# Linear attention ahead of two MLP stages: the state's product with q in quarter arrays, without a block-diagonal copy of the state

## The chip, the cores and the metric

One core of one Trainium2 chip runs the whole program in one launch. The time is device microseconds of an execution; the kernel before takes 1095.89 us (median of 3 runs, 1095.53 to 1095.96).

## The reference

Three stages follow each other. The attention is a recurrence over 768 tokens, for 4 batches and 8 heads of 64 dimensions:

```
state = gamma[h] * state + outer(k[t], v[t])        # 64 x 64 per head
y[t]  = scale * (q[t] @ state)
```

Its output, 3072 tokens by 512, goes through an MLP with a rational activation, g = P(h) / (Q(h) + 1e-6), with h = x @ w_in (512 to 2048) and g @ w_out (2048 to 512). Then a router picks one of 8 experts for each token, and each expert is relu(x @ w1) @ w2 (512 to 1024 to 512), scaled by the gate. All is float32; the large products are made as three products of a high and a low part (hi*hi, hi*lo, lo*hi).

## The kernel before, in words

The attention is computed in chunks of 128 tokens, 24 of them (4 batches of 6), four chunks to a group of 512 tokens, six groups. Group g's rational MLP runs over 16 tiles f of 128 hidden columns. Each engine has its own instruction list, written by hand, and semaphores between them.

TensorE (`pe`) does for tile f: `mm1(g, f + 3)` (12 products of 512 columns into `bank_h`) and `mm2(g, f)` (12 products of 512 columns into the four `acc` banks). Between them stand slots, two for each f. In the slots of group g the attention of group g + 1 is made: for chunk c, slot 6c+3 holds `scores` and slot 6c+5 holds `output`; the router of group g - 1 has slots 6c+1 and 6c+2. So the 24 chunks fall into 4 in the opening, 4 in the first group's slots and 16 in the loop over groups 1 to 4; the last group has none.

A chunk goes like this. `scores` (L490) makes k^T q for each head, 64 rows of the array at a time, heads of odd index in the lower rows; the two halves write to two PSUM banks. VectorE's `mask` (L1042) copies them out as `probs`. `output` first makes the chunk's own k^T v (L503, the update, 64 columns of the array at a time), then v times `probs` (L508, into the other bank, also 64 columns at a time), then adds the old state's product with q (L512): `state_bd` holds the states of two heads as the two diagonal blocks of a 128x128 array, so four products of 128x128 by 128 columns do the eight heads. Each of these float32 products shows in the trace as two matmul records.

On VectorE, `update_state` (slot 6c+5) adds the update to the state, times `keep` (0 at the start of a batch, else 1), and multiplies by the decay; it waits for `update_ready` (k^T v done) and for `bd_ready` (the old state is copied). `copy_x1` (slot 6c+6) waits for `y_ready` and copies y, times `ydecay`, to `x1_raw` as one instruction of 512 columns. On ScalarE, `place_state` (slot 6c+3, and four times in the opening) copies the state into the two diagonal blocks of `state_bd` with two instructions, times `keep`; `state_bd`'s other blocks are zeroed once. ScalarE then casts `x1_raw` to the high part `x1_hi` and VectorE subtracts for `x1_lo` (`split_x1`, at f = 12), which `mm1` of the next group needs at f = 13 (the copy to `x1_hi` also waits until the group's own `mm1` is done with it).

In the opening ScalarE's list is: `place_state` of chunks 0, 1, 2, the split of the first piece of w_in (`split_win(0)`), the cast of x1's chunk 0, `split_win(1)`, `place_state(0, 3)`, chunk 1, `split_win(2)`, `split_win(3)`, chunks 2 and 3. VectorE's is: mask 0, mask 1, then for each chunk the update, the copy and the mask of chunk c + 2, with `split_win_low(2)` ahead of the update of chunk 3. In the first group ScalarE has, in f = 1, 4, 7, 10, a `place_state` ahead of the split of a piece of w_in or w_out, whose low part VectorE makes next.

SyncE loads the next chunk when `y_ready` says that the last one is used. GpSimd (`pool`) scales v, and does four of the element-wise steps of each tile f.

Of the kernel before, what the change touches and what calls it, by code (L numbers as in the profile page):

```python
# [25 lines left out]
P = 128  # L26
# [7 lines left out]

CONST = {}
CONST_COLS = 0
for _name, _cols in (("causal", 128), ("vdecay", 8), ("chunkdecay", 4), ("keep", 24), ("ident", 128),
                     ("before", 128), ("ones", 128), ("iota128", 128), ("iota32", 32),
                     ("tokenid", 24), ("expert", 8), ("blockfirst", 24)):
    CONST[_name] = (CONST_COLS, CONST_COLS + _cols)  # L40
    CONST_COLS += _cols
# [5 lines left out]
def at(i, per, k):  # L47

    return i * per + k


def opened(count):

    return count + 1


def rational_moe_kernel(nc, H, D, heads, w_in, w_out, rat_a, rat_b, modality, w_gate, mod_bias, w1, w2, const, out):
# [6 lines left out]
    PAIRS = H // 2  # L64
# [15 lines left out]
    with ctx:  # L80
# [5 lines left out]
        def loop_sem(name):  # L86

            looped.append(sem(name))
            return looped[-1]

        def sb(name, shape, dt=F32, stack=ctx):
            return stack.enter_context(nc.sbuf_tensor(name, shape, dt))
# [35 lines left out]

        tile_rows = sb("tile_rows", [P, GC, DM], F32, early)
        state = sb("state", [P, PAIRS, D], F32, early)  # L130
        state_bd = sb("state_bd", [P, PAIRS, P], F32, early)
        ydecay = sb("ydecay", [P, YDECAY_COLS], F32, early)
        probs = sb("probs", [P, 2, PAIRS, P], F32, early)
        work = sb("work", [P, 12, 512], F32, early)
# [72 lines left out]
        state_added = loop_sem("state_added")  # L207
        scores_ready = loop_sem("scores_ready")
        probs_ready = loop_sem("probs_ready")
        update_ready = loop_sem("update_ready")  # L210
        state_ready = loop_sem("state_ready")
        bd_ready = loop_sem("bd_ready")
        y_ready = loop_sem("y_ready")
        x1_hi_ready = loop_sem("x1_hi_ready")
        x1_lo_ready = loop_sem("x1_lo_ready")
# [260 lines left out]
        def _(pe):  # L476
            def scores(g, c):
# [13 lines left out]
                                             start=True, stop=True)  # L491
                t.then_inc(scores_ready, 1)

            def output(g, c):

                k, v = by_head(g, c, K_), by_head(g, c, V_)
                qT, probs = transposed(g, c, QT), probs_of(g, c)
                bank = banks_of(g, c)
                pe.wait_ge(probs_ready, opened(at(g, 2 * GC, 2 * c + 2)))
                pe.wait_ge(v_scaled, opened(at(g, GC, c + 1)))  # L500
                for p in range(PAIRS):
                    for o in range(2):
                        t = nc.tensor.matmul(bank[0][o * D:(o + 1) * D, p * D:(p + 1) * D],  # L503
                                             k[:, 2 * p + o, :], v[:, 2 * p + o, :], start=True, stop=True)
                t.then_inc(update_ready, 1)
                for p in range(PAIRS):
                    for o in range(2):
                        nc.tensor.matmul(bank[1][o * D:(o + 1) * D, p * P:(p + 1) * P], v[:, 2 * p + o, :],  # L508
                                         probs[:, o, p, :], start=(p == 0), stop=False, skip_group_check=True)
                pe.wait_ge(bd_ready, opened(at(g, 2 * GC, 2 * c + 2)))  # L510
                for p in range(PAIRS):
                    t = nc.tensor.matmul(bank[1][:, p * P:(p + 1) * P], state_bd[:, p, :], qT[:, p, :], start=False,  # L512
                                         stop=(p == PAIRS - 1), skip_group_check=True)
                t.then_inc(y_ready, 1)


# [204 lines left out]
        def _(act):  # L721
# [5 lines left out]
                act.wait_ge(wout_in[i], 16)  # L727
                nc.scalar.copy(wout_pieces[i][2], wout_pieces[i][1]).then_inc(wout_hi_done, 1)

            def place_state(g, c):  # L730

                act.wait_ge(state_ready, opened(at(g, GC, c)))
                act.wait_ge(y_ready, opened(at(g, GC, c)))
                for o in range(2):
                    r = slice(o * D, (o + 1) * D)
                    nc.scalar.activation(state_bd[r, :, o * D:(o + 1) * D], state[r], ACT.Copy,
                                         scale=C("keep", r)[:, bass.ds(at(g, GC, c), 1)]).then_inc(bd_ready, 1)

            def split_x1(g, chunks=range(GC)):
                act.wait_ge(x1_copied, opened(at(g, GC, chunks[-1] + 1)))  # L740
                if not (isinstance(g, int) and g == 0):
# [56 lines left out]
            def nothing(g, c):  # L798
                pass

            act.wait_ge(zeroed, 2)
            act.wait_ge(const_in, 16)
            place_state(0, 0)
            place_state(0, 1)
            place_state(0, 2)
            split_win(0)
            split_x1(0, [0])
            split_win(1)
            place_state(0, 3)
            split_x1(0, [1])  # L810
            split_win(2)
            split_win(3)
# [12 lines left out]

            def group(g, first=False, last=False):
                router = None if first else (copy_x2T, nothing)
                attention = None if last else (place_state, nothing, nothing)
                if not first:
                    copy_sums(g - 1)  # L830
                for f in range(FT):
                    slots(2 * f, g, router, attention)
                    tile(numerator, f + LAG - 1, g, last)
                    tile(high, f + 1, g, last)
                    slots(2 * f + 1, g, router, attention)
                    if first and f < WCH // 2:
                        split_win(WCH // 2 + f)
                    if first and wout_piece_at(f) is not None:
                        split_wout(wout_piece_at(f))
                    if f + LAG == FT - 1 and not last:  # L840
                        split_x1(g + 1)
                    tile(denominator, f + LAG, g, last)
# [181 lines left out]
        @block.vector  # L1024
        def _(dve):
            nc.vector.memset(state[:], 0.0).then_inc(zeroed, 1)
            nc.vector.memset(state_bd[:], 0.0).then_inc(zeroed, 1)
            dve.wait_ge(zeroed, 2)
            dve.wait_ge(const_in, 16)
            decay = C("chunkdecay").unsqueeze(2).to_broadcast([P, PAIRS, D])  # L1030
            causal = C("causal").unsqueeze(1).to_broadcast([P, PAIRS, P])
# [11 lines left out]
                                            causal, ALU.mult).then_inc(probs_ready, 1)  # L1043

            def update_state(g, c):
                dve.wait_ge(update_ready, opened(at(g, GC, c + 1)))
                dve.wait_ge(bd_ready, opened(at(g, 2 * GC, 2 * c + 2)))
                nc.vector.scalar_tensor_tensor(state[:], state[:], C("keep")[:, bass.ds(at(g, GC, c), 1)],
                                               banks_of(g, c)[0][:, 0:PAIRS * D].rearrange("d (p e) -> d p e", p=PAIRS),
                                               ALU.mult, ALU.add).then_inc(state_added, 1)  # L1050
                dve.wait_ge(state_added, opened(at(g, GC, c + 1)))
                nc.vector.tensor_tensor(state[:], state[:], decay, ALU.mult).then_inc(state_ready, 1)

            def copy_x1(g, c):
                dve.wait_ge(y_ready, opened(at(g, GC, c + 1)))
                if not (isinstance(g, int) and g < 2):
                    dve.wait_ge(x2_stored, opened(16 * at(g - 2, GC, GC)))
                    dve.wait_ge(x2_transposed, opened(at(g - 2, GC, c + 1)))
                nc.vector.tensor_tensor(x1_raw[:, c], banks_of(g, c)[1][:].rearrange("d (p t) -> d p t", p=PAIRS),  # L1059
                                        ydecay[:].rearrange("d (p t) -> d p t", p=PAIRS), ALU.mult).then_inc(x1_copied, 1)  # L1060

            def split_x1(g):
                for c in range(GC):
# [255 lines left out]
def shape_constants(heads, head_dim, seq, tiles, experts):  # L1319

    import numpy as np

    gamma = 1.0 - 2.0 ** (-5.0 - np.arange(heads))
    scale = 1.0 / np.sqrt(head_dim)
    t = np.arange(P)
    c = np.zeros((P, CONST_COLS + YDECAY_COLS), np.float32)

    def put(name, values):
        a, b = CONST[name]
        c[:, a:b] = np.asarray(values).reshape(-1, b - a)  # L1330


    put("causal", t[:, None] <= t[None, :])
    put("vdecay", gamma[None, :] ** -(t[:, None] + 1.0))
    put("chunkdecay", np.repeat(gamma.reshape(heads // 2, 2).T, head_dim, axis=0) ** float(P))
    put("keep", np.arange(tiles) % (seq // P) != 0)
    put("ident", np.eye(P))
    put("before", t[:, None] < t[None, :])
    put("ones", np.ones(P))
    put("iota128", t)  # L1340
    put("iota32", np.arange(32))
    put("tokenid", t[:, None] + P * np.arange(tiles)[None, :] - 4096.0)
    put("expert", np.arange(experts) - float(experts))
    put("blockfirst", P * np.arange(24))
    of_rows = np.repeat(gamma.reshape(heads // 2, 2).T, head_dim, axis=0)
    c[:, CONST_COLS:] = (of_rows[:, :, None] ** (t + 1.0) * scale).reshape(P, YDECAY_COLS)
    return c


def laid_out(q, k, v):  # L1350

    import numpy as np

    b, h, s, d = q.shape
    chunks = s // P
    by_dim = [x.reshape(b, h // 2, 2, chunks, P, d).transpose(0, 3, 2, 5, 1, 4).reshape(b, chunks, P, 512) for x in (q, k)]
    by_token = [x.reshape(b, h, chunks, P, d).transpose(0, 2, 3, 1, 4).reshape(b, chunks, P, 512) for x in (k, v)]
    return np.ascontiguousarray(np.stack(by_dim + by_token, axis=3))

# [22 lines left out]
```

## Time and profile before

| what | value |
|---|---|
| median of 3 runs | 1095.89 us |
| the profiled execution, its own time | 1096.08 us |
| its span | 1094.3 us, 19183 instructions |
| busy TensorE, weight loads | 1037.0 us (95%), 855.3 us |
| busy VectorE, GpSimd, ScalarE | 706.6, 686.7, 560.5 us |
| chain that ended last: TensorE, VectorE, issue, ScalarE | 83%, 9%, 3%, 2% |
| matmul records of scores / update / v times probs / state times q | 384 / 384 / 384 / 192 |

Times are from the span's start. Weight loads (PEld) run beside matmuls (PE). A matmul's end in the profile is modelled and includes its way through the array; the distance between starts is what a matmul costs in a stream.

### The profile page before, as it was taken

To read this page: it belongs to the slowest core of one execution; us is meant where nothing else is said; L and a number is where in the kernel's file an instruction comes from. 1 tells how busy PE (TensorE), PEld (TensorE's weight loads), DVE (VectorE), ACT (ScalarE), POOL (GpSimd) and SP (SyncE) were. 2 spreads that over 40 slices of the span, in tenths; PEclk is the share of its full clock that TensorE was granted. 3 is DMA by queue.
4 is the path that set the end of the run, shared out by engine and by line. 5 is a ranking of instruction groups with operands and counts; after the bars stand their busy time and mean duration, and the time that the engine had idled before them with its cause. 6 is when DMAs were issued, how large, how long until landed. Compare 5 with 4: busy or idle time off the path is not lost.

```text
span 1094.3 us, 19183 instructions
## 1 busy us (share of the span) xinstructions
PE 1037.0 (95%) x5733; PEld 855.3 (78%) x5734; DVE 706.6 (65%) x722; ACT 560.5 (51%) x898; POOL 686.7 (63%) x505
## 2 busy tenths in 40 slices
PE   6889989999999999999999999569999999999995
PEld 5668868888888888888888887558888888888884
DVE  4899997778877887787778776753424335244221
ACT  3666667556755665566557766223424324234211
POOL 3679878878987898779877998423424233244121
PEclk9889989999999999999999999679999999999998
DMA  9411201111111111111111004335415052450100
GB/s 341 185 40 40 77 9 70 40 39 56 60 38 38 63 52 38 41 68 44 38 38 38 1 1 154 116 109 193 162 54 193 26 192 73 157 192 29 39 28 16
DMA packets 29815, 87.18 MB, mean 80 GB/s; under 512 B 4300, under 2 KB 4428, under 8 KB 27216
## 3 DMA queue, kind: packets, MB, share of 16 engines
q1 hardware_dynamic: 21440, 67.82, 17.5%
q0 software_dynamic: 4880, 12.59, 3.4%
q10 hardware_dynamic: 3456, 6.29, 1.5%
q8 instruction: 19, 0.31, 0.1%
q14 instruction: 20, 0.16, 0.1%
HBM read 76.20 MB, written 13.89 MB: 82 GB/s over the span
## 4 chain that ended last, share of the span: by engine, by line
PE 83%; DVE 9%; issue 3%; ACT 2%; POOL 1%; DMA 1%; ACTq 0%; SPq 0%; DVEq 0%; POOLq 0%
PE bank L535 21%; PE bank L668 15%; PE bank L690 15%; PE bank L545 14%; PE bank L549 7%; DVE work L1074 4%; PE bank L677 2%; PE bank L490 2%; PE bank L512 2%; PE bank L508 2%; PE bank L574 1%; PE bank L652 1%; DVE work L1084 1%; PE bank L503 1%; PE bank L564 1%
## 5 line engine op out<-in xcount | busy, mean ns | idle before, releaser
L1074 DVE RECIPROCAL work<-work 128x256 f32<-128x256 f32 x192 | 328.6, 1732 | 44.1 <-POOL work L929 44.1
L929 POOL TENSOR_TENSOR work<-work 128x512 f32<-128x512 f32 x96 | 139.6, 1454 | 85.6 <-ACT work L757 85.5
L545 PE MATMUL bank<-wout_hi,g_hi 128*128 128x512 f32 x384 | 156.5, 408 | 1.0 <-issue 1.0
L545 PE MATMUL bank<-wout_lo,g_hi 128*128 128x512 f32 x384 | 151.1, 394 | 0.0
L989 POOL DMA_INDIRECT out<-e_y_sb,slot_token x29 | 29.7, 1023 | 193.0 <-ACT e_y_sb L881 191.8
L937 POOL TENSOR_TENSOR work<-work 128x512 f32<-128x512 f32 x96 | 132.4, 1379 | 7.5
L934 POOL TENSOR_TENSOR work<-work 128x512 f32<-128x512 f32 x96 | 130.4, 1358 | 8.7 <-ACT work L765 7.1
L941 POOL TENSOR_TENSOR g_lo<-work,g_hi 128x512 fp32r<-128x512 f32 x96 | 127.4, 1327 | 10.6 <-ACT g_hi L772 10.6
L772 ACT CAST g_hi<-work 128x512 fp32r<-128x512 f32 x96 | 59.9, 624 | 132.4 <-DVE work L1084 105.1
L668 PE MATMUL bank<-w_parts,x_hi 128*128 x464 | 123.2, 398 | 2.9 <-DVE x_lo L1270 2.9
L690 PE MATMUL bank<-w_parts,h_hi 128*128 x464 | 118.2, 397 | 2.2 <-DVE h_lo L1277 2.2
L1277 DVE TENSOR_TENSOR h_lo<-bank,h_hi 128x512 fp32r<-128x512 f32 x58 | 37.4, 686 | 125.6 <-ACT h_hi L865 125.6
L535 PE MATMUL bank<-x_hi,win_hi 128*128 128x512 f32 x384 | 107.9, 403 | 8.2 <-ACT x_hi L744 7.7
L1084 DVE TENSOR_TENSOR work<-work 128x512 f32<-128x512 f32 x96 | 106.7, 1112 | 7.0 <-POOL work L937 3.7
L535 PE MATMUL bank<-x_hi,win_lo 128*128 128x512 f32 x384 | 104.5, 395 | 0.0
L535 PE MATMUL bank<-x_lo,win_hi 128*128 128x512 f32 x384 | 104.5, 394 | 0.0
L549 PE MATMUL bank<-wout_hi,g_lo 128*128 128x512 f32 x384 | 103.8, 392 | 0.1
L668 PEld LDWEIGHTS bank<-w_parts,x_hi 128*128 128x128 f32 x464 | 85.6, 189 | 19.7 <-issue 3.5
L690 PEld LDWEIGHTS bank<-w_parts,h_hi 128*128 128x128 f32 x464 | 85.0, 188 | 19.0 <-issue 2.4
L364 POOL TENSOR_TENSOR w_parts<-raw,w_parts 128x1024 f32 (+1 forms) x27 | 71.6, 2667 | 40.7 <-ACT w_parts L357 40.7
L535 PEld LDWEIGHTS bank<-x_hi,win_hi 128*128 128x128 f32 x384 | 71.4, 191 | 23.9 <-DVE tile_rows L1059 4.2
L860 ACT CAST x_hi<-bank 128x512 fp32r<-128x512 f32 x31 | 18.2, 586 | 138.7 <-PE bank L652 137.7
(149 smaller groups left out, 1800.5 us busy)
## 6 DMA issues: line engine op xcount, KB each, us to landing
raw<-in_moe_w SPq DMA_DIRECT2D x16, 2048.0 KB, 9.1
att<-in_heads SPq DMA_DIRECT2D x20, 1024.0 KB, 4.8
x_scratch<-tile_rows ACTq DMA_DIRECT2D x24, 256.0 KB, 2.2
win_raw<-in_moe_w_in SPq DMA_DIRECT2D x8, 512.0 KB, 11.4
wout_raw<-in_moe_w_out SPq DMA_DIRECT2D x8, 512.0 KB, 13.9
first_att<-in_heads SPq DMA_DIRECT2D x6, 512.0 KB, 8.6
att<-in_heads SPq DMA_DIRECT2D x2, 512.0 KB, 5.2
rows<-x_scratch,slot_token POOLq DMA_INDIRECT x32, 3.4
```

Source lines behind the costliest of these rows:

```text
L364: eng.tensor_tensor(lo, raw, hi.bitcast(F32), ALU.subtract).then_inc(lo_done, 1)
L535: t = nc.tensor.matmul(bank_h[f % 2][:], wt[:, kk, fs], xt[:, kk, :], start=(n == 0 and kk == 0), stop=(n == 2 and kk == KT - 1))
L545: nc.tensor.matmul(acc[c][:], g_hi[:, f % 2, c * P:(c + 1) * P], wt[:, f, :], start=(f == 0 and n == 0), stop=False)
L549: t = nc.tensor.matmul(acc[c][:], g_lo[:, f % 2, c * P:(c + 1) * P], wout_hi[:, f, :], start=False, stop=(f == FT - 1))
L668: t = nc.tensor.matmul(bank_eh[half][:], x, w, start=(n == 0), stop=(n == len(terms) - 1))
L690: t = nc.tensor.matmul(bank_out[:], h, w, start=(n == 0), stop=(n == len(terms) - 1))
L929: nc.gpsimd.tensor_tensor(h_den[:, s], h_den[:, s], h_q2[:, s], ALU.add).then_inc(den_ready, 1)
L934: nc.gpsimd.tensor_tensor(h_p23[:, s], h_p23[:, s], h_sq[:, s], ALU.mult).then_inc(pool_step, 1)
L937: nc.gpsimd.tensor_tensor(num, num, h_p23[:, s], ALU.add).then_inc(pool_done, 1)
L941: nc.gpsimd.tensor_tensor(g_lo[:, f % 2], h_num[:, f % 4], g_hi[:, f % 2].bitcast(F32), ALU.subtract).then_inc(g_lo_ready, 1)
L1074: nc.vector.reciprocal(den, den).then_inc(recip_done, 1)
L1084: nc.vector.tensor_tensor(num, num, den, ALU.mult).then_inc(g_ready, 1)
```

## The change

`place_state`, `state_bd`, `bd_ready` and `update_ready` are gone. The eight heads are laid out so that rows 0 to 63 hold heads 0 to 3 and rows 64 to 127 hold heads 4 to 7 (`laid_out`, `chunkdecay`). The product of state and q is made of eight products of 64x64 by 128 columns, from `state` itself; of four that follow each other, two read the upper rows and two the lower, two write the upper half of the output and two the lower, and the two row halves write to two banks. y therefore lies in the left half of two banks, the update in the right half of the first. The copy of y is two instructions of 256 columns. The update waits for `y_ready`. The zero at a new batch moves from the update to the decay after the last chunk of a batch (`keepnext`).

```diff
             def output(g, c):
...
+                if not isinstance(g, int):
+                    wait_state(g, c)
                 pe.wait_ge(probs_ready, opened(at(g, 2 * GC, 2 * c + 2)))
                 pe.wait_ge(v_scaled, opened(at(g, GC, c + 1)))
-                for p in range(PAIRS):
+                for j in range(PAIRS):
                     for o in range(2):
-                        t = nc.tensor.matmul(bank[0][o * D:(o + 1) * D, p * D:(p + 1) * D],
-                                             k[:, 2 * p + o, :], v[:, 2 * p + o, :], start=True, stop=True)
-                t.then_inc(update_ready, 1)
-                for p in range(PAIRS):
+                        h = o * PAIRS + j
+                        nc.tensor.matmul(bank[0][o * D:(o + 1) * D, 2 * P + j * D:2 * P + (j + 1) * D],
+                                         k[:, h, :], v[:, h, :], start=True, stop=True)
+                for o in range(2):
+                    for j in range(PAIRS):
+                        nc.tensor.matmul(y_of(bank, o, j), v[:, o * PAIRS + j, :], probs[:, o, j, :],
+                                         start=(j < 2), stop=False, skip_group_check=True)
+                if isinstance(g, int):
+                    wait_state(g, c)
+                for n in range(PAIRS // 2):
                     for o in range(2):
-                        nc.tensor.matmul(bank[1][o * D:(o + 1) * D, p * P:(p + 1) * P], v[:, 2 * p + o, :],
-                                         probs[:, o, p, :], start=(p == 0), stop=False, skip_group_check=True)
-                pe.wait_ge(bd_ready, opened(at(g, 2 * GC, 2 * c + 2)))
-                for p in range(PAIRS):
-                    t = nc.tensor.matmul(bank[1][:, p * P:(p + 1) * P], state_bd[:, p, :], qT[:, p, :], start=False,
-                                         stop=(p == PAIRS - 1), skip_group_check=True)
+                        r = slice(o * D, (o + 1) * D)
+                        for j in (2 * n, 2 * n + 1):
+                            t = nc.tensor.matmul(y_of(bank, o, j), state[r, j, :], qT[r, j, :], start=False,
+                                                 stop=(n == PAIRS // 2 - 1), skip_group_check=True)
                 t.then_inc(y_ready, 1)
...
+            def y_of(bank, o, j):
+                half = j % 2
+                return bank[o][half * D:(half + 1) * D, j // 2 * P:(j // 2 + 1) * P]
+            def wait_state(g, c):
+                if isinstance(g, int) and g == 0 and c == 0:
+                    pe.wait_ge(zeroed, 1)
+                else:
+                    pe.wait_ge(state_ready, opened(at(g, GC, c)))
...
-            act.wait_ge(zeroed, 2)
-            act.wait_ge(const_in, 16)
-            place_state(0, 0)
-            place_state(0, 1)
-            place_state(0, 2)
             split_win(0)
             split_x1(0, [0])
             split_win(1)
-            place_state(0, 3)
...
-                attention = None if last else (place_state, nothing, nothing)
+                attention = None
...
             def update_state(g, c):
-                dve.wait_ge(update_ready, opened(at(g, GC, c + 1)))
-                dve.wait_ge(bd_ready, opened(at(g, 2 * GC, 2 * c + 2)))
-                nc.vector.scalar_tensor_tensor(state[:], state[:], C("keep")[:, bass.ds(at(g, GC, c), 1)],
-                                               banks_of(g, c)[0][:, 0:PAIRS * D].rearrange("d (p e) -> d p e", p=PAIRS),
-                                               ALU.mult, ALU.add).then_inc(state_added, 1)
+                dve.wait_ge(y_ready, opened(at(g, GC, c + 1)))
+                nc.vector.tensor_tensor(state[:], state[:],
+                                        banks_of(g, c)[0][:, 2 * P:].rearrange("d (p e) -> d p e", p=PAIRS),
+                                        ALU.add).then_inc(state_added, 1)
                 dve.wait_ge(state_added, opened(at(g, GC, c + 1)))
-                nc.vector.tensor_tensor(state[:], state[:], decay, ALU.mult).then_inc(state_ready, 1)
+                nc.vector.scalar_tensor_tensor(state[:], state[:], C("keepnext")[:, bass.ds(at(g, GC, c), 1)], decay,
+                                               ALU.mult, ALU.mult).then_inc(state_ready, 1)
...
-                nc.vector.tensor_tensor(x1_raw[:, c], banks_of(g, c)[1][:].rearrange("d (p t) -> d p t", p=PAIRS),
-                                        ydecay[:].rearrange("d (p t) -> d p t", p=PAIRS), ALU.mult).then_inc(x1_copied, 1)
+                for o in range(2):
+                    t = nc.vector.tensor_tensor(x1_raw[:, c, 2 * o:2 * o + 2],
+                                                banks_of(g, c)[o][:, 0:2 * P].rearrange("d (p t) -> d p t", p=2),
+                                                ydecay[:, o * 2 * P:(o + 1) * 2 * P].rearrange("d (p t) -> d p t", p=2),
+                                                ALU.mult)
+                t.then_inc(x1_copied, 1)
...
-    by_dim = [x.reshape(b, h // 2, 2, chunks, P, d).transpose(0, 3, 2, 5, 1, 4).reshape(b, chunks, P, 512) for x in (q, k)]
+    by_dim = [x.reshape(b, 2, h // 2, chunks, P, d).transpose(0, 3, 1, 5, 2, 4).reshape(b, chunks, P, 512) for x in (q, k)]
```

## Rows read from the trace of the kernel before

**Rows 1.** The page: busy us, share of the span, instructions.

```profile
PE 1037.0 (95%) x5733; PEld 855.3 (78%) x5734; DVE 706.6 (65%) x722; ACT 560.5 (51%) x898; POOL 686.7 (63%) x505
```

**Rows 2.** Busy time by stage: length; PE, PEld, DVE, ACT, POOL; PEclk, DMA.

```profile
0.00:45.00 45.00, 32.47 (x272) 26.71 (x273) 26.51 (x35) 21.22 (x34) 16.40 (x16) 0.92 0.86 320
45.00:164.00 119.00, 109.23 (x607) 88.18 (x608) 112.57 (x93) 77.18 (x124) 98.70 (x71) 0.94 0.10 37
164.00:273.00 109.00, 109.00 (x658) 89.35 (x657) 85.42 (x76) 69.51 (x116) 89.46 (x69) 1.00 0.14 50
```

**Rows 3.** The same stages, state times q (L512) alone: length; PE, PEld.

```profile
0.00:45.00 45.00, 5.07 (x32) 4.30 (x32) 0.92 0.86 320
45.00:164.00 119.00, 5.55 (x32) 4.69 (x32) 0.94 0.10 37
164.00:273.00 109.00, 4.63 (x32) 3.87 (x32) 1.00 0.14 50
```

**Rows 4.** The chain of waits, 20 to 142 us: start, us, what.

```profile
22.07 2.09 DVE state L1052
...
24.19 0.51 ACT state_bd L736
...
25.87 0.96 ACT win_hi L724
...
28.92 0.61 DVE tile_rows L1059
...
56.13 0.49 ACT state_bd L736
...
101.14 0.51 ACT state_bd L736
...
139.13 0.61 DVE tile_rows L1059
```

**Rows 5.** Timeline of PE around a group's last output: start, us, what.

```profile
352.12 0.69 PE L503 MATMUL bank<-att 128*64 128x64 f32 x16
352.63 1.05 PE L508 MATMUL bank<-probs,att 128*64 128x128 f32 x16
353.61 1.16 PE L512 MATMUL bank<-att,state_bd 128*128 128x128 f32 x8
354.52 0.48 PE L545 MATMUL bank<-wout_hi,g_hi 128*128 128x512 f32 x1
354.84 0.39 PE L545 MATMUL bank<-wout_lo,g_hi 128*128 128x512 f32 x1
```

**Rows 6.** Timeline of PE, narrow windows: the last pairs of L508 and L490.

```profile
353.40 0.28 PE L508 MATMUL bank<-probs,att 128*64 128x128 f32 x2
...
346.21 0.28 PE L490 MATMUL bank<-att 64*128 64x128 f32 x2
346.42 0.50 PE L545 MATMUL bank<-wout_hi,g_hi 128*128 128x512 f32 x1
346.75 0.39 PE L545 MATMUL bank<-wout_lo,g_hi 128*128 128x512 f32 x1
```

**Rows 7.** Timeline of DVE and ACT, a group's last chunk, with idle time before.

```profile
353.05 0.48 DVE L1048 SCALAR_TENSOR_TENSOR state<-state,cst,bank 128x256 f32<-128x256 f32 x1 [0.78 <-PE bank L503]
353.56 0.42 DVE L1052 TENSOR_TENSOR state<-state,cst 128x256 f32<-128x256 f32 x1
...
357.18 0.68 DVE L1059 TENSOR_TENSOR tile_rows<-bank,ydecay 128x512 f32<-128x512 f32 x1
...
360.96 0.69 DVE L1066 TENSOR_TENSOR x_lo<-tile_rows,x_hi 128x512 fp32r<-128x512 f32 x1 [1.44 <-ACT x_hi L744]
...
360.31 2.18 ACT L744 CAST x_hi<-tile_rows 128x512 fp32r<-128x512 f32 x4 [2.06 <-PE bank L535]
```

**Rows 8.** Groups of instructions by line: busy us, mean ns, idle before.

```profile
L1059 DVE TENSOR_TENSOR tile_rows<-bank,ydecay 128x512 f32<-128x512 f32 x24 | 16.3, 680 | 2.6 <-PE bank L512 2.6
L1048 DVE SCALAR_TENSOR_TENSOR state<-state,cst,bank 128x256 f32<-128x256 f32 x24 | 11.0, 457 | 9.4 <-PE bank L503 9.4
```

More of the change, by code:

```diff
@@ L36 @@
 CONST_COLS = 0
-for _name, _cols in (("causal", 128), ("vdecay", 8), ("chunkdecay", 4), ("keep", 24), ("ident", 128),
+for _name, _cols in (("causal", 128), ("vdecay", 8), ("chunkdecay", 4), ("keepnext", 24), ("ident", 128),
                      ("before", 128), ("ones", 128), ("iota128", 128), ("iota32", 32),
@@ L130, in rational_moe_kernel @@
         state = sb("state", [P, PAIRS, D], F32, early)
-        state_bd = sb("state_bd", [P, PAIRS, P], F32, early)
         ydecay = sb("ydecay", [P, YDECAY_COLS], F32, early)
@@ L209, in rational_moe_kernel @@
         probs_ready = loop_sem("probs_ready")
-        update_ready = loop_sem("update_ready")
         state_ready = loop_sem("state_ready")
-        bd_ready = loop_sem("bd_ready")
         y_ready = loop_sem("y_ready")
@@ L728, in split_wout @@
                 nc.scalar.copy(wout_pieces[i][2], wout_pieces[i][1]).then_inc(wout_hi_done, 1)
[L730 to L737, printed above, removed]
             def split_x1(g, chunks=range(GC)):
@@ L1026, in _ @@
             nc.vector.memset(state[:], 0.0).then_inc(zeroed, 1)
-            nc.vector.memset(state_bd[:], 0.0).then_inc(zeroed, 1)
-            dve.wait_ge(zeroed, 2)
+            dve.wait_ge(zeroed, 1)
             dve.wait_ge(const_in, 16)
@@ L1334, in shape_constants @@
     put("vdecay", gamma[None, :] ** -(t[:, None] + 1.0))
-    put("chunkdecay", np.repeat(gamma.reshape(heads // 2, 2).T, head_dim, axis=0) ** float(P))
-    put("keep", np.arange(tiles) % (seq // P) != 0)
+    put("chunkdecay", np.repeat(gamma.reshape(2, heads // 2), head_dim, axis=0) ** float(P))
+    put("keepnext", np.arange(1, tiles + 1) % (seq // P) != 0)
     put("ident", np.eye(P))
```

## The prediction

> **What bounds the kernel now.** I read the busy shares first: TensorE is busy 1037.0 of the span, the next engine 706.6 [rows 1]. An average over stages says little, so the second view is the busy time by stage [rows 2]. In the loop (164 to 273 us and the stages after it) PE is busy in 109.00 us of 109.00, with the clock at its full 2.4 GHz, and VectorE (DVE) in 85.4: there every microsecond taken from PE's list is a microsecond of the program, and other engines matter only if they come late. The opening and the first group are another kernel: PE is busy 32.47 of 45 and 109.23 of 119, DVE 112.57 of 119. So the third view is the chain of waits through these stages. From 22 to 142 us it runs over DVE, with pieces of ScalarE (ACT) and GpSimd, and the copies of the state to `state_bd` are on it: at 24.19, 56.13 and 101.14 (each with a second of the same length behind it) [rows 4]. The change therefore has two prices to work out: PE's time in 16 chunks of the loop, and links of the chain in 8 chunks before it.
>
> **PE's list, per chunk.** Scores, update and v times probs keep their sizes. Four products of 128x128 become eight of 64x64; each float32 product is two records in either form, so 8 records become 16 (the loop's stages show 32 records each, 8 for each of four chunks [rows 3]).
>
> What does a record cost? v times probs uses half of the columns: its 16 records start in pairs, the first at 352.63 and the last pair at 353.40, so seven rounds take 0.77 us, 0.11 a round, two records in each [rows 5, 6]. Scores, with half of the rows, ends in such a pair too [rows 6]. State times q starts at 353.61 and the next product, `mm2`, at 354.52: 0.91 us for 8 records, again 0.11 each [rows 5]. So a record of 128 columns takes 0.11 us and two in different halves of the array share it, whether the halves are of rows or of columns. No row shows four quarters at once. Bounds: four share a round (4 rounds), or two do (8), or none do (16). I take 4 rounds: row halves and column halves each run side by side in the trace, and the quarters differ in one or the other.
>
> A change of form costs something. Between the last pair of v times probs and the first record of state times q lie 0.21 us instead of 0.11; the same 0.21 lies between scores and `mm2`, whose second record then comes 0.33 after the first, with the full array's first weights not yet there [rows 6]. For 64 columns the first weights cost less: the update's 16 records of 64 columns would take 8 rounds of 0.055, 0.44, and take 0.51, so 0.07 [rows 5]. State times q and `mm2` have one form today, afterwards two: one more change.
>
> Before, from the first record of state times q to the second of `mm2`: 354.84 - 353.61 = 1.23 us. After: 0.07 + 4 x 0.11 + 0.10 + 0.33 = 0.94. Each chunk saves 0.29 us, 16 chunks 4.6 us.
>
> The added `wait_state` ahead of the loop's output costs nothing: `scores` of the same chunk waited for the same count. No DMA is moved; SyncE's load of the next chunk hangs on `y_ready`, which comes about 0.5 us earlier, and GpSimd's list is untouched.
>
> **A rule that speaks against it.** The update's 16 records start within 0.51 us, 0.032 each, and 16 quarter records in 4 rounds need one each 0.028 [rows 5]. The Trainium skill (TensorE: Matmul & The Clock Gate, section "Wait — 56ns, not 53.3ns?") says that with decoding in hardware switched off the sequencer spends about 62 ns on each matmul. By that the 16 records would take 0.99 us, no less than today, and the total, as an estimate, would be 1097.6. The update's rows contradict it on this chip. The same page (section "Measured speedup vs the span model") gives 3.07 for four row tiles, not 4. By that the quarters would take 5.2 rounds, and the total would be an estimate of 1090.9; no row here decides that.
>
> **DVE in the loop.** The update now waits for `y_ready`. In a group's last chunk it starts at 353.05, 0.24 after the update's records end (352.12 + 0.69), having idled 0.78 for them [rows 5, 7]. The end of y was 353.61 + 1.16 = 354.77; with the last round starting 0.48 earlier it is 354.29, plus 0.24: 354.53. So DVE starts this 1.48 us later. Behind it in DVE's queue stand the second reciprocal and the multiply of a tile, then the copy of y, then the split of x1. The copy itself becomes two of 256 columns: a 256-column instruction that reads a bank takes 0.457 and one without 0.42, two of 0.45 less 0.680 are +0.22 [rows 7, 8]. The copy thus ends at 357.86 + 1.70 = 359.56. ACT's cast to `x1_hi` starts at 360.31 on a release by PE, 0.29 earlier afterwards: 360.02 [rows 7]. The margin is 0.46 us and nothing stalls. DVE also idles 1.44 before the split of x1, which absorbs most of the rest [rows 7]. Per group the cost is four times 1.70 at most, 6.8 us, out of 109 - 85.4 = 23.6 us of idle time [rows 2]. So nothing; without that cover it costs what a rival below says. Update and decay swap their forms (0.457 and 0.42) and sum to the same.
>
> **The opening and the first group.** ACT's two copies for chunk 3 begin at 24.19, when DVE's decay ends (22.07 + 2.09), and hold the casts of w_in behind them; DVE waits for the cast that ends at 26.83 and finishes y's last copy at 28.92 + 0.61 = 29.53 [rows 4]. After, the casts run as their pieces land, and from 24.16 DVE's own list is next late: the copy of chunk 2 (0.90), then the low part of w_in, the update and the decay, which took 28.92 - 26.83 = 2.09 [rows 4], then the last copy (0.90), together 3.9, so 28.1: 1.4 us earlier. The bounds are wide: that decay takes 2.09 where one in the loop takes 0.42 [rows 4, 7]. If it is met by nothing it gains 1.7 more; if the decay of the chunk before is stretched so instead, 2.0 are lost. I take 1.4.
>
> In the first group two pairs of state copies lie on the chain, 2 x 0.50 each, ahead of a cast that DVE waits for [rows 4]: their removal gives 2.0. Four copies of y lie there, of which the last is shown (139.13): 4 x 0.22 = 0.9 is lost. That PE saves its share there too is worth nothing, since the chain goes over DVE. Sum before the loop: 1.4 + 2.0 - 0.9 = 2.5 us.
>
> **Sum.** 4.6 + 2.5 = 7.1 us off the profiled execution's 1096.08: 1089.0. That execution lies 0.2 above the median of 1095.89, so I forecast 1088.8.
>
> **Rivals.**
> 1. Five rounds instead of four, because the two records of a product must follow each other and two pairs overlap by only one round. For it: no row shows four at once. Each chunk saves 0.18, the loop 2.9: 1090.5.
> 2. Two at a time: the quarters share as halves do and no further, 8 rounds, as when records are issued no faster than those of v times probs (0.055). Then the chunk loses 0.07 + 0.88 + 0.43 - 1.23 = 0.15, the loop 2.4, and the gain before the loop cancels it: 1095.8. Against it: the update's records come at 0.032.
> 3. One at a time: 16 rounds, 1.03 us lost per chunk, 16.5 in the loop: 1109.9, slower. It decides in the stage between 353.61 and 354.84: the program gets slower once a chunk there loses more than 2.5 / 16 = 0.16 us, that is from 8.1 rounds on. Against it: pairs in both directions.
> 4. DVE comes late at a group's end. If the copy of y ends more than 0.46 us later than worked out, `x1_hi` is late and PE waits, four times. Each further microsecond costs 4 us; from 1.8 beyond the margin on, the whole is slower (3 beyond: 1100.8). For it: DVE's list is exactly there at its longest. Against: 23.6 us of idle time per group.
> 5. The chain before the loop gains nothing, because another link (GpSimd's steps, a stretched decay) takes its place, and the copies still cost 0.9: 1092.2.
>
> **How the numbers follow.** Forecast 0.52, first rival 0.15, second 0.09, third 0.05, fourth 0.05, fifth 0.14. Within 0.2% (2.2 us, what can be told from no change) lies the second alone, and a small part of the others: 0.10. Slower by more: the third and half of the fourth, 0.07. Faster: 0.83. The range goes down to 1085.0 (the opening's better bound, 1.7, and two microseconds for rounds and changes of form that cost less than taken) and up to 1094.0, past the first and fifth rival and not quite to the second.
>
> **What would show it.** In the timeline of PE, the quarter records should start four to a round of about 0.11 us, 16 in about 0.5 us, and `mm2`'s second record should come 0.94 us after the first of them. The loop's group should be 1.2 us shorter (4 x 0.29), with PE still without idle time. In DVE's rows the update should wait for the line of state times q, and the first idle time before the split of x1 should shrink from 1.44 to near nothing. The last copy of y in the first group's slots should end near 137.2 instead of 139.74 (139.13 + 0.61). I am wrong about the array if the quarters start in twos or ones; about the cover if PE idles before the first `mm1` of a group in the loop; about the chain if the second group starts no earlier.

## The result, and the profile after

The changed kernel takes 1086.45 us (median of 5, 1083.29 to 1088.84) against 1095.89 (5 runs, 1093.90 to 1096.64): a ratio of 0.9921 [0.9907, 0.9934]. 1088.8 was forecast. The profiled execution is the slowest of its five, 1088.84 with a span of 1087.0, and lies 7.24 below that of before (1096.08); 7.1 was forecast between the two.

Busy shares of the changed kernel: engine, us, share, instructions.

```profile
PE 1029.1 (95%) x5925; PEld 843.3 (78%) x5926; DVE 710.4 (65%) x745; ACT 535.8 (49%) x850; POOL 690.8 (64%) x505
```

PE has 192 instructions more and 7.9 us of busy time less than in [rows 1]. Now by stage, as in [rows 2], with two more windows: the border of the first two groups, and routing behind the last group.

```profile
0.00:45.00 45.00, 30.82 (x306) 24.89 (x308) 28.00 (x39) 18.59 (x29) 17.65 (x17) 0.92 0.86 320
45.00:164.00 119.00, 110.39 (x659) 87.54 (x657) 114.00 (x98) 74.43 (x120) 100.00 (x72) 0.96 0.12 45
164.00:273.00 109.00, 109.00 (x698) 88.62 (x698) 86.53 (x81) 66.76 (x112) 92.13 (x70) 1.00 0.14 49
120.00:142.00 22.00, 17.31 (x105) 13.07 (x105) 21.76 (x24) 11.48 (x19) 14.01 (x11) 0.89 0.14 48
660.00:735.00 75.00, 53.16 (x246) 44.54 (x245) 44.08 (x83) 26.09 (x38) 33.23 (x23) 0.75 0.41 142
```

In the loop PE is still busy in 109.00 us of 109.00, so a shorter list there is a shorter program. DVE is still full in the stage before (114.00 of 119), and at the border of the first two groups it is busy in 21.76 of 22 while PE idles.

Where the time went is read from three points in PE's timeline (us from the span's start): the first `mm1` of the second group, that of the sixth, and the last `mm2`.

| profiled execution | 2nd group | 6th group | last mm2 | end of span |
|---|---|---|---|---|
| before | 142.00 | 580.58 | 682.31 | 1094.3 |
| after | 137.96 | 571.85 | 673.57 | 1087.0 |

4.04 us are gained before the loop. From the second to the sixth group, where the 16 loop chunks lie, 438.58 become 433.89: 4.69. From there to the last `mm2` both take 101.7. Behind it 412.0 becomes 413.4, so 1.4 us are given back. There the routing window stands: a clock of 0.75 means 37.5 of its 75 us at 1.2 GHz; before it was 0.77, 34 us:

```profile
660.00:735.00 75.00, 53.19 (x249) 44.38 (x248) 44.74 (x82) 28.18 (x43) 37.97 (x28) 0.77 0.39 138
```

That length is not the same in every execution: 34 to 41 us among the profiles of the changed kernel and its variants below, 34 in both profiles with the block-diagonal products. The changed kernel's times scatter by 5.5 us in five runs. So the profiled execution's 7.2 us can be split into steps; of the median's 9.4 the remaining 2.2 can't.

PE's timeline at a group's last output, to lay beside [rows 5]; the last line, from a narrow window at the end of state times q, shows its last four records alone.

```profile
346.11 0.69 PE L514 MATMUL bank<-att 128*64 128x64 f32 x16
346.63 1.05 PE L518 MATMUL bank<-probs,att 128*64 128x128 f32 x16
347.60 0.67 PE L526 MATMUL bank<-att,state 64*64 64x128 f32 x16
348.20 0.50 PE L559 MATMUL bank<-wout_hi,g_hi 128*128 128x512 f32 x1
348.54 0.39 PE L559 MATMUL bank<-wout_lo,g_hi 128*128 128x512 f32 x1
...
347.98 0.29 PE L526 MATMUL bank<-att,state 64*64 64x128 f32 x4
```

The quarters start in four rounds of four: at 0, 0.16, 0.27 and 0.38 us, the records of a round 0.007 apart. From the first record (347.60) to `mm2`'s second (348.54) it takes 0.94 us where it took 1.23.

DVE's, ACT's and GpSimd's (POOL) timelines in the same chunk, beside [rows 7]; in brackets the idle time before.

```profile
348.34 0.42 DVE L1045 TENSOR_TENSOR state<-state,bank 128x256 f32<-128x256 f32 x1 [1.68 <-PE bank L526]
348.90 0.74 DVE L1049 SCALAR_TENSOR_TENSOR state<-state,cst 128x256 f32<-128x256 f32 x1
...
351.35 1.38 DVE L1086 TENSOR_TENSOR work<-work 128x512 f32<-128x512 f32 x1
352.64 0.74 DVE L1058 TENSOR_TENSOR tile_rows<-bank,ydecay 128x256 f32<-128x256 f32 x2
...
354.97 1.22 DVE L1068 TENSOR_TENSOR x_lo<-tile_rows,x_hi 128x512 fp32r<-128x512 f32 x2
...
354.01 2.19 ACT L749 CAST x_hi<-tile_rows 128x512 fp32r<-128x512 f32 x4 [0.63 <-PE bank L549]
...
348.08 1.29 POOL L928 TENSOR_TENSOR work<-work 128x512 f32<-128x512 f32 x1 [0.69 <-ACT work L762]
```

The update now waits for the line of state times q. The copies end at 353.38; ACT's cast would have waited for PE until 354.01 anyhow. The 1.44 us of idle time ahead of the split of x1 are gone. The decay (348.90) takes 0.74 where it took 0.42: it starts while a GpSimd instruction runs (348.08 to 349.37) and ends 0.28 us after it. The last section comes back to this.

The chain of waits before the loop, to lay beside [rows 4]: start, us, what.

```profile
2.15 7.63 DMA first_att<-in_heads
...
21.98 2.64 DVE state L1049
24.62 0.67 DVE tile_rows L1058 x2
25.28 1.13 DVE win_lo L279
26.42 0.34 DVE state L1045
26.78 0.48 DVE state L1049
27.27 0.68 DVE tile_rows L1058 x2
...
54.13 1.66 DVE work L1076
55.79 0.96 DVE win_lo L279
...
76.03 1.36 POOL work L928
...
128.94 1.49 DVE bias_term L1128
130.45 1.33 DVE bias_sb L1132
...
135.03 0.68 DVE tile_rows L1058 x2
```

No ACT copy of the state stands on it; at 54 to 57 us DVE's own list runs through. The last copy of y in the first group's slots ends at 135.71, before at 139.74. Between 72 and 100 us the chain now runs over GpSimd for 24 us, where before it had none of GpSimd there and stayed on DVE: another link did take over, and still the chain is shorter. At its start stands the first load of the attention's data, 7.63 us here; before it took less:

```profile
2.15 6.99 DMA first_att<-in_heads
```

### The profile page after: what moved, and what is told of

Same layout as the page of the kernel before. It is cut to its first block, busy times and chain, and to the rows that moved or that the text cites. A ratio compares the mean times of both kernels' runs of the same rounds, so it can differ in the third digit from the quotient of the medians.

```text
span 1087.0 us, 19443 instructions
## 1 busy us (share of the span) xinstructions
PE 1029.1 (95%) x5925; PEld 843.3 (78%) x5926; DVE 710.4 (65%) x745; ACT 535.8 (49%) x850; POOL 690.8 (64%) x505
## 4 chain that ended last, share of the span: by engine, by line
PE 83%; DVE 8%; POOL 3%; issue 2%; ACT 2%; DMA 1%; SPq 0%; ACTq 0%; DVEq 0%; POOLq 0%
PE bank L549 21%; PE bank L682 15%; PE bank L704 15%; PE bank L559 14%; PE bank L563 7%; DVE work L1076 3%; PE bank L691 2%; PE bank L487 2%; PE bank L518 2%; PE bank L588 1%; PE bank L666 1%; PE bank L514 1%; PE bank L526 1%; POOL work L928 1%; DVE work L1086 1%
## 5 line engine op out<-in xcount | busy, mean ns | idle before, releaser
L559 PEld LDWEIGHTS bank<-wout_hi,g_hi 128*128 128x128 f32 x384 | 72.6, 189 | 21.3 <-issue 5.0
```

The source lines that it names most:

```text
L559: nc.tensor.matmul(acc[c][:], g_hi[:, f % 2, c * P:(c + 1) * P], wt[:, f, :], start=(f == 0 and n == 0), stop=False)
```

## The experiments

"Loop group" below is the mean length of the third to fifth group: 108.86 us before, 107.64 after.

**The changed kernel a second time.**

> The changed kernel once more, beside the others on one chip. Its profile showed 8.7 us gained up to 600 us (4.0 before the loop, 4.7 in the loop's 16 chunks) and 1.4 us lost again between the stages, where the clock stood at 1.2 GHz for 37.6 us instead of 34.1. If that loss belongs to the one execution, the median here is 1085 to 1088 and the gain 8 to 10 us; if it belongs to the change, the gain stays near 7.

1087.68 us (1086.12 to 1089.56), ratio 0.9925 [0.9910, 0.9941]: the first result again. Its profile has the same loop group (107.59), starts the second group at 136.09 and takes 416.6 from the last `mm2` to the end, with a clock of 0.73 in the routing window. The opening ended 1.5 us earlier than in the first profile: the first group's `mm1` starts at 27.33 instead of 28.84. The first load took 5.88 us there instead of 7.63.

**Two records at a time, by order?** Four products that follow each other now use the same column half, so that a strict order would leave at most two records to a round.

```
-for n in range(PAIRS // 2):
+for j in (0, 2, 1, 3):
     for o in range(2):
-        for j in (2 * n, 2 * n + 1): t = nc.tensor.matmul(...)
+        t = nc.tensor.matmul(...)
```

> The same eight quarter products in another order (columns 0, 2, 1, 3 of both row halves), so that only two neighbours lie in different quarters. Theory (the loop's gain is four quarters in one round): 16 records take 7 to 8 rounds of 0.11 us instead of 4, each chunk of the loop 0.33 to 0.44 longer, 16 chunks 5.3 to 7.0 us, and the loop is then no shorter than before the change; about 1092 to 1094, with the gain before the loop left. Rival (the loop got shorter through ScalarE's missing copies and the waits, not through the array): the order changes nothing, within 1 us of e1.

1086.20 us, ratio 0.9924 [0.9904, 0.9944]: no change. PE's timeline, the second line again the last records alone:

```profile
345.46 0.68 PE L525 MATMUL bank<-att,state 64*64 64x128 f32 x16
...
345.84 0.30 PE L525 MATMUL bank<-att,state 64*64 64x128 f32 x4
```

Four to a round as before, so this order did not make rounds of two, and the number of rounds had to be changed in another way.

**Two quarters, then one.** Outputs in one column half only, so that two records can lie side by side; then the upper rows alone as well, so that none can. Each keeps the 16 records of 128 columns. What is left out of the computation stands in the expectations.

```
-y_of(bank, o, j)
+y_of(bank, o, j - j % 2)          # both
-r = slice(o * D, (o + 1) * D)
+r = slice(0, D)                   # the second
```

> Left out: the products of the heads of odd column place do not reach their own half of the output; they are added into the upper half, so that only two of the four quarters of the array (upper and lower rows, left columns) are used, by the same 16 records. In e2 the order alone changed nothing: the trace showed four records to a round although only two neighbours differ, with the second pair 0.020 us behind the first instead of 0.007, as if records further back in the list were taken first. Here no record for another quarter exists. Theory (a round holds one record per quarter): 8 rounds, 4 x 0.11 = 0.44 us more per chunk, 16 chunks 7.0 us in the loop; 1093 to 1095. Rival (a quarter takes records faster than one in 0.11 us): less than 2 us more than e1.

> Left out: all eight products use the upper rows and the upper half of the output, so that one quarter of the array gets all 16 records. Theory: 16 rounds, 12 x 0.11 = 1.3 us more per chunk than in the change, 16 chunks 21 us in the loop, slower than the kernel before by about 12: 1106 to 1109 (the third rival of the prediction, which was 1109.9). Rival (the rounds overlap, or weights are the limit at half of that): 1097 or less.

PE's timelines, of the kernel with two and then of the kernel with one:

```profile
350.18 1.14 PE L526 MATMUL bank<-att,state 64*64 64x128 f32 x16
...
351.58 0.39 PE L559 MATMUL bank<-wout_lo,g_hi 128*128 128x512 f32 x1
...
350.99 0.33 PE L526 MATMUL bank<-att,state 64*64 64x128 f32 x2
```

```profile
358.20 1.96 PE L526 MATMUL bank<-att,state 64*64 64x128 f32 x16
...
360.42 0.39 PE L559 MATMUL bank<-wout_lo,g_hi 128*128 128x512 f32 x1
...
359.88 0.27 PE L526 MATMUL bank<-att,state 64*64 64x128 f32 x1
```

The last round now holds two records, then one. From the first record to `mm2`'s second it takes 1.40 and 2.22 us: 0.94 plus four rounds (0.46) and plus twelve (1.28), 0.11 each. The time of the first is 1095.73 us, ratio 1.0007 [0.9998, 1.0016]: with two to a round the change would have gained nothing, as the second rival said. That it also named the time (1095.8) is luck: a chunk loses 0.17 us as priced (0.15), but from the second to the sixth group 3.6 us are lost instead of 2.4, and 4.65 are gained before the loop instead of 2.5. Its loop group is 109.94, 2.30 longer than after's: 4 x 0.46 = 1.8, and about 0.4 in a place that was not looked for, where the router's transposes wait for DVE's copy. With one to a round the loop group is 112.86, 5.22 or 1.30 a chunk longer. That kernel's 1099.33 us (1.0039 [1.0026, 1.0052]) is not to be compared as a whole: its altered values fill 28 expert blocks instead of 29, so there is less work behind the routing. Up to its last `mm2` it is 22.4 us longer than after.

**The state copies kept.** The quarters read a plain copy of the state that ACT makes where `place_state` stood, and PE waits for it.

```
+state_cp = sb("state_cp", [P, PAIRS, D], F32, early)
-pe.wait_ge(state_ready, opened(at(g, GC, c)))
+pe.wait_ge(bd_ready, opened(at(g, 2 * GC, 2 * c + 2)))
...
+nc.scalar.activation(state_cp[r], state[r], ACT.Copy).then_inc(bd_ready, 1)
```

> The quarters as in the change, but from a copy of the state that ScalarE makes where place_state stood, with the same waits (two instructions of 64 rows, bd_ready for TensorE). Theory (two separate gains): the loop keeps its 4.7 us, the first 140 us lose most of their 4.0; 1090 to 1092. Rival (the copies cost nothing, other edits moved the chain): within 1 us of e1.

1091.37 us, ratio 0.9964 [0.9950, 0.9977]. The loop group is 107.61, so the array's gain is all there; the second group starts at 141.25, and of the 4.04 us before the loop 0.75 is left. The chain of waits in the first group:

```profile
55.19 0.42 ACT state_cp L750
...
55.63 0.41 ACT state_cp L750
...
56.07 1.06 ACT win_hi L737
...
57.15 0.98 DVE win_lo L281
```

The two copies stand ahead of the cast of w_in in ACT's list, and DVE waits for that cast: the link that [rows 4] show at 56.13.

**The kernel before, copies behind the casts.** Only the order of ACT's list in the first group is changed; the block-diagonal products stay.

```
-slots(2 * f + 1, g, router, attention)
+if not first: slots(2 * f + 1, g, router, attention)
 ...                               # the casts of w_in and w_out
+if first: slots(2 * f + 1, g, router, attention)
```

> The kernel before, with one move: in the first group place_state stands behind the splits of w_in and w_out in ScalarE's list instead of ahead of them. Theory (the copies lie on the chain only because VectorE waits for the casts behind them): 2 us faster than before, 1093.9. Rival (another link takes their place, GpSimd's steps or TensorE waiting for the copy): within 1 us of before, or slower.

1092.38 us, ratio 0.9978 [0.9968, 0.9988]: 3.2 us less with none of the change made. The second group starts at 138.87, the first group is 2.9 us shorter (111.56 to 108.63), the loop group stays at 108.87. ACT's timeline:

```profile
55.76 1.05 ACT L724 CAST win_hi<-win_raw 128x1024 fp32r<-128x1024 f32 x1
...
57.65 1.03 ACT L736 ACTIVATE state_bd<-state,cst 64x256 f32<-64x256 f32 x2
```

The same copies take the same 1.03 us. Behind the cast nobody waits for them; ahead of it they cost 2.9 in the first group.

**The update late in the loop.** A reciprocal of 1.75 us that nobody reads goes ahead of the update in a group's last chunk.

```
+if c == GC - 1 and not isinstance(g, int):
+    nc.vector.reciprocal(spare[:], ydecay[:, 0:GT // 2])
```

> The change, with one reciprocal of 256 columns (1.73 us, its result unused) ahead of the update of each group's last chunk in the loop, on VectorE. In the trace of the change that copy of y ends 353.39, the low part of x1 is ready 0.98 us ahead of its product and VectorE idles no more before it. Theory (the cover is nearly used up): x1's parts come 1.7 us later and TensorE waits about 0.8 us in each of four groups, 3 us: 1089 to 1091. Rival (there is cover further back): within 1 us of e1. If a wait also brings the clock down to 1.2 GHz, 1095 and more.

1087.88 us, ratio 0.9937 [0.9919, 0.9956]; loop group 107.71: TensorE shows no wait, and the 3 us did not come. DVE's timeline:

```profile
346.49 1.75 DVE L1047 RECIPROCAL spare<-ydecay 128x256 f32<-128x256 f32 x1 [1.69 <-PE bank L527]
348.67 0.48 DVE L1052 SCALAR_TENSOR_TENSOR state<-state,cst 128x256 f32<-128x256 f32 x1
...
350.85 0.69 DVE L1089 TENSOR_TENSOR work<-work 128x512 f32<-128x512 f32 x1
351.46 0.75 DVE L1061 TENSOR_TENSOR tile_rows<-bank,ydecay 128x256 f32<-128x256 f32 x2
```

Pushed back, the decay takes 0.48 instead of 0.74 and the multiply 0.69 instead of 1.38, as they now miss the GpSimd instructions that they ran into. So about 1 us of the 1.75 is taken up, and the copies end 0.67 later against PE, 0.04 past the margin of 0.63. The cover is thicker than its idle time says, and this experiment reaches just its end: ACT's cast starts 0.16 later against PE, and the loop group is 0.07 longer. What a longer delay costs was not run.

**A further step: the router bias at the opening.** The first group's chain holds the bias steps (128.94 and 130.45). Their two loads now go ahead of those of w_in, and the steps stand ahead of the first group's tiles in DVE's list.

```
+bias_start()
+for m in range(NM): bias_of(m)        # before the first group
-if first and f == FT - 6: bias_start()
-if first and f - (FT - 5) in range(NM): bias_of(f - (FT - 5))
```

> The change, and the eight small instructions that make the router's bias (5.9 us of VectorE in the first group, 4.1 of them on the chain between 127.7 and 131.8) moved to the opening, where VectorE idles for GpSimd; their two small loads are issued ahead of w_in. Theory (VectorE is the link that ends the first group): the second group starts 4 to 5 us earlier than in the change, about 1082. Rival (TensorE's own list or GpSimd is right behind): 1 us or less.

1081.20 us (1080.85 to 1081.73), ratio 0.9872 [0.9858, 0.9886]: faster than both. PE's timeline where the second group starts, its first products and those of the low part of x1: after first, then this kernel, then the low part in the kernel with the copies behind the casts; last, this kernel's window over the border.

```profile
137.95 2.07 PE L549 MATMUL bank<-x_hi,win_hi 128*128 128x512 f32 x4 [4.69 <-ACT x_hi L749]
...
141.72 2.07 PE L549 MATMUL bank<-x_lo,win_hi 128*128 128x512 f32 x4
```

```profile
133.79 1.19 PE L550 MATMUL bank<-x_hi,win_hi 128*128 128x512 f32 x4 [0.61 <-ACT x_hi L750]
...
135.74 1.13 PE L550 MATMUL bank<-x_lo,win_hi 128*128 128x512 f32 x4
```

```profile
142.61 1.20 PE L535 MATMUL bank<-x_lo,win_hi 128*128 128x512 f32 x4 [1.64 <-DVE x_lo L1069]
```

```profile
120.00:142.00 22.00, 21.39 (x132) 16.91 (x131) 21.83 (x21) 14.68 (x25) 19.48 (x14) 1.00 0.15 48
```

The chain is 4.2 us shorter, PE idles 0.61 instead of 4.69, and the clock stays at 1.00 where it was 0.89. The first four products of `mm1` took 2.07 there and take 1.19. The second group shrinks too, from 110.97 to 108.14: 2.8 us more than the chain gave. About 1.8 of that is the low part of x1, whose products start 1.95 us behind the group's first instead of 3.77, as DVE has the last bias steps no longer to do ahead of it and its subtraction no longer runs into a GpSimd instruction. The other 1.0 goes to the clock as an estimate, from the kernel before and the one with the copies behind the casts: with the clock at 1.2 GHz (from 142 to 146 us) the second group takes 111.99, with 1.00 at the border 110.92, and there TensorE still waits 1.64 us for the low part. The spans differ by 7.1.

## Why the prediction was right, point by point

- **The array (4.6 forecast, 4.69 measured).** Four rounds of 0.11, 0.94 us from the first quarter to `mm2`'s second record, forecast and measured. The row halves and column halves of [rows 5, 6] did multiply. 4, 8 and 16 rounds were each run, and the time followed at 0.11 a round, so what the first three rivals differed in, the number of rounds, is measured. The Trainium skill (TensorE: Matmul & The Clock Gate, "Wait — 56ns, not 53.3ns?") gives some 62 ns of sequencer to each matmul with decoding in hardware off; here 16 start within 0.40 us, 0.025 each, so nothing of that size is paid. Whether decoding in hardware was off no run shows, so that the update's rows contradict the rule, as the prediction has it, is more than they show. The Trainium skill's 3.07 for four row tiles (the same page, "Measured speedup vs the span model") does not carry over to quarters: 16 rounds became 4, and the stage with its changes of form went from 2.22 to 0.94 us.
- **DVE in the loop (nothing forecast, nothing measured).** Against the first quarter the copies end 1.53 us later than before (353.38 - 347.60 against 357.86 - 353.61), 1.70 was worked out, and ACT's cast starts 0.29 earlier, as forecast. The margin is 0.63 instead of 0.46. That update and decay sum to the same was wrong: the decay now runs into a GpSimd instruction and takes 0.74 instead of 0.42; an earlier start behind y (0.07 instead of 0.24), a shorter multiply (1.38 instead of 1.58) and shorter copies make up for it. The fourth rival did not occur, and with 1.75 us added only its edge was reached.
- **The copies of y (a mis-sized term).** 0.9 was to be lost on the first group's chain, as 2 x 0.45 against 0.68 each. Measured: 0.74 for the pair, on the chain 0.67 to 0.68 against 0.61. The pair costs 0.06 to 0.07 more than one instruction, not 0.22, and of the four pairs two are left on the chain (at 111.19 and 135.03), the others stand where it runs over GpSimd: about 0.14 in all. A mean for one such instruction, from [rows 8], is no price for one in a pair.
- **The state copies on the chain (2.0 forecast).** The mechanism is shown from both sides: kept in place, they take back 3.3 of the 4.04 us; moved in ACT's list without anything else, they give 2.9. In the changed kernel the first group is 2.5 shorter (109.1 against 111.56; 2.5 to 3.3 in the profiles with this first group), which with the 0.14 of the copies of y is 2.6 for the chain. The 2.0 was the copies' own length only. What the other 0.6 is, the runs do not single out.
- **The opening (1.4 forecast).** 30.43 became 28.84, 1.6 less, and that is close by luck: the first load took 0.64 longer. From that load's end on, the opening is 2.2 us shorter here, 2.0 in the second profile and 2.4 in that of the reordered quarters. The path was right, DVE's own list from 24.62 to 27.95, 3.3 us for the 3.9 forecast. What was missed lies ahead of it: there the chain runs over TensorE's list, and the update starts 0.8 us earlier behind the load.
- **Before the loop, together (2.5 forecast, 4.04 measured).** The difference is the copies of y (0.8), the state copies (0.6) and the opening (0.8), less the longer load (0.6); the forecast for the last copy of y, 137.2, was 1.5 too late. The fifth rival had its link right, GpSimd's steps take over a part of the chain, and its price wrong: the second group starts 4.04 earlier, and the order experiment alone gives 2.9.
- **What balanced it.** 1.4 us behind the last `mm2`, in the routing at 1.2 GHz. The time behind it goes with the low clock's length: 412.0 to 412.1 in three profiles with 34 us of it, 413.3 to 415.0 in five with 37.5, 416.6 in one with 41. No step of the change touches that part, but both profiles with block-diagonal products have 34 us and six of seven with quarters and all 29 expert blocks have more, so whether the change has a part in it stays open. That 7.1 was forecast and 7.24 measured is therefore luck in part: 1.5 us more before the loop and 1.4 lost in the routing cancel. The medians differ by 9.4 and, the second time, by 7.9.

## What to carry to other kernels

In these runs independent float32 products on quarters of the array share a round four at a time, so the price of such a stage is its rounds plus the change of form, both to be read from half-array products already in the trace. A copy that costs nothing in a steady loop can sit ahead of something urgent in an in-order list elsewhere: look in each stage at what stands behind it and who waits for that; moving it may give what removing it gives. In a stage that one engine bounds, take small steps out of that engine's list into an earlier gap; the gain can exceed their place on the chain, because what stands behind them in the list (here the low part of x1, 1.8 us) comes earlier too, and because a TensorE that idles less may keep its clock (here 1.0 us). Before a short DVE step is priced, look at what GpSimd does when it starts.

## What the runs showed of the hardware

- Quarter records seem to start by free quarter, not strictly by place in the list; this is inferred from the starts, as the trace does not name a record's quarter. A round's records start 0.007 us apart where the next one that is free stands two places on in the list, 0.013 where it stands four on (the kernel with two to a round), and 0.020 where it stands six on (between the second and third in the reordered kernel). That is 0.0033 us a place. In the last three rounds of the kernel with two to a round the two start 0.056 apart, which this does not explain. Whether records are taken past blocked ones or wait in lists of their own the trace does not tell.
- DVE's decays and multiplies, which have both inputs in SBUF, end a fixed time after a GpSimd instruction that was running when they started. In the changed kernel 20 of 24 decays start with more than 0.25 us of a GpSimd instruction to run: they take 0.62 to 2.64 us and all end 0.28 to 0.29 after it; the other four take 0.485. Of 90 multiplies (128x512) up to 640 us 73 end 0.55 after it, the other 17 take 0.69 to 0.70. The reciprocals, with one input, and the copies of y, out of PSUM, take the same either way (1.69 to 1.75, 0.41 to 0.42). In the same way the same 128x192 instruction takes 1.49 us at 128.94, 0.36 at 137.41, and 0.36 at 34.05 when done at the opening, with GpSimd idle both times. GpSimd's timeline for that step and for the decay at 21.98 of the opening:

```profile
128.91 1.29 POOL L933 TENSOR_TENSOR work<-work 128x512 f32<-128x512 f32 x1
...
19.65 4.69 POOL L279 TENSOR_TENSOR win_lo<-win_raw,win_hi 128x1024 fp32r<-128x1024 f32 x2 [1.31 <-ACT win_hi L738]
```

The first ends at 130.20 and DVE's step at 130.42; the second at 24.34 and the decay at 24.62.
